# Load order, a third v buffer, early identity matmuls and unrolled programs in a kernel of linear attention and two MLPs

## The chip, the cores and the metric

The kernel runs on one core of a Trainium2 chip. The metric is device time in microseconds (us), from the start of an execution to its end; several executions are timed and the median is given. One further execution was taken with the hardware profiler; its rows are what this document reads. The core has a matrix engine (TensorE, PE in the rows; PEld is its weight load), a vector engine (VectorE, DVE), a scalar engine (ScalarE, ACT), GpSimd (POOL) and SyncE (SP), which here only issues DMAs. Each engine runs its own program in order and they meet at semaphores.

## The reference

Three stages in a row, all in float32:

```python
B, H, S, D = 2, 8, 768, 64
# 1: linear attention with a decaying state, per batch row and head
for t in range(S):
    state = gamma * state + k[:, :, t] outer v[:, :, t]
    y[:, :, t] = scale * (q[:, :, t] @ state)
x = y as [B*S, H*D] = [1536, 512]
# 2: MLP, d_ff = 2048
h = x @ w_in;  x = (max(h, 0) + alpha * min(h, 0)) @ w_out
# 3: MLP with a rational activation, d_ff = 2048
h = x @ w2_in; g = (a0 + a1 h + a2 h^2 + a3 h^3) / (1 + |b0||h| + |b1| h^2 + 1e-6)
out = g @ w2_out
```

## The kernel before

The attention is computed in chunks of 128 tokens. Six chunks of two batch rows make 12 units; unit u is chunk u // 2 of row u % 2. A unit needs three tiles of 128 tokens by 512 (all heads), 256 KB each in pieces of 256 bytes: q, k and v. VectorE multiplies q and k by a table of decays (`scale`, L425). TensorE then does five things per unit: it transposes the scaled q and k against an identity (`transposes`, L687), multiplies them to scores (`scores`, L698), forms this unit's share of the state (`key_values`, L712, with v), the part of the output that comes from the old state (L724, from unit 2 on) and the part from the masked scores and v (L732; both in `outputs`). ScalarE copies the transposes, the state and the outputs out of PSUM (L281, L298, L285), VectorE masks the scores (`mask_scores`, L433) and takes the low part of the output (`y_lo`, L448). The matrix products of the MLPs are made of high and low parts, three products for one.

TensorE's order in the attention: transposes, scores and key_values of unit 0, transposes of unit 1; then for each unit u `outputs(u)`, `key_values(u+1)`, `scores(u+1)`, `transposes(u+2)`. Units 2 to 7 run in a loop of two units per turn (`Fori`), the rest is written out. VectorE's order at the start: scale of units 0 and 1, then a wait for `decay_step`, one small multiply (L466) and five small multiplies that make the decay tables of all chunks (L442), then the mask of unit 0, scale of unit 2, and so on.

SyncE issues the loads in this order: `token_decay`, q, k and v of unit 0, q and k of unit 1, `decay_step`, four weight tiles of the first MLP (blocks 0 and 1 of w_in and w_out, `load_in` L189 and `load_out` L195), q and k of unit 2, v of unit 1 (L183), then q and k of unit u with v of unit u - 1. q, k and v have two buffers each. q and k of unit u wait until those of unit u - 2 are scaled (`scaled`); v of unit u waits until the outputs of unit u - 2 are done (`y_done`). ScalarE issues three small loads at its start: `alpha_sb` (2048 separate elements of four bytes), `a_sb` and `b_sb`, which only the MLPs read. GpSimd makes the identity and the mask, and splits each weight tile into its high and low part (L623, L626) as it lands.

After the attention the first MLP follows: `first_product` (L749, L752, L753), an activation on VectorE, `second_product` (L807). The first two `first_product` calls stand before and after `outputs` of the last unit. VectorE and ScalarE wait for the three small loads only here.

Of the kernel before, what the change touches and what calls it, by code (L numbers as in the profile page):

```python
# [31 lines left out]
P = 128  # L32
HIGH_BLOCKS = 6
LAG = 3


def build(nc, q, k, v, w1_in, w1_out, alpha, w2_in, w2_out, a, b, decay, out):
# [18 lines left out]
    with ExitStack() as ctx:  # L56
# [3 lines left out]
        def sem(name):  # L60
            return ctx.enter_context(nc.semaphore(name))


        with ExitStack() as att:
            def ab(name, shape):
                return att.enter_context(nc.sbuf_tensor(name, shape, F32))

            raw_q = ab("raw_q", [P, 2, DM])
            raw_k = ab("raw_k", [P, 2, DM])
            vt = ab("vt", [P, 2, DM])  # L70
            qs = ab("qs", [P, 2, DM])
# [56 lines left out]
        one_made = sem("one_made")  # L128
        q_loaded = [sem(f"q_loaded{i}") for i in range(2)]
        k_loaded = [sem(f"k_loaded{i}") for i in range(2)]  # L130
        v_loaded = [sem(f"v_loaded{i}") for i in range(2)]
        w_loaded = [sem(f"w_loaded{i}") for i in range(4)]
        table_made = sem("table_made")
        step_made = sem("step_made")
# [37 lines left out]

        @block.sync
        def _(sp):
            def load_qk(c, r):

                for src, dst, loaded in ((q, raw_q, q_loaded), (k, raw_k, k_loaded)):
                    sp.dma_start(dst[:, r, :].rearrange("p (h d) -> p h d", d=D),  # L178
                                 src[r, :, bass.ds(c * P, P), :].rearrange("h s d -> s h d")
                                 ).then_inc(loaded[r], 16)  # L180

            def load_v(c, r):
                sp.dma_start(vt[:, r, :].rearrange("p (h d) -> p h d", d=D),  # L183
                             v[r, :, bass.ds(c * P, P), :].rearrange("h s d -> s h d")
                             ).then_inc(v_loaded[r], 16)

            def load_in(w_in, f, slot):

# [4 lines left out]
            def load_out(w_out, f, slot):  # L193

                sp.dma_start(staged[:, slot + 1, :], w_out[bass.ds(f * P, P), :]  # L195
                             ).then_inc(w_loaded[slot + 1], 16)

            sp.dma_start(token_decay[:, :], decay[:, 0:2 * H]).then_inc(decay_loaded, 16)
            load_qk(0, 0)
            load_v(0, 0)  # L200
            load_qk(0, 1)

            sp.wait_ge(decay_loaded, 16)
            sp.dma_start(decay_step[:, :], decay[P - 1:P, 0:2 * H].to_broadcast([P, 2 * H])
                         ).then_inc(decay_loaded, 16)
            for r in range(2):
                load_in(w1_in, r, 2 * r)
                load_out(w1_out, r, 2 * r)

            def load_chunk(c, first=False):  # L210

                for r in range(2):

                    sp.wait_ge(scaled, 4 * c + (2 * r - 2))
                    load_qk(c, r)
                    if not (first and r == 0):

                        sp.wait_ge(y_done, 2 * c + (r - 2))
                    load_v(c + (r - 1), 1 - r)
            load_chunk(1, first=True)  # L220
            with sp.Fori(2, CHUNKS) as c:
                load_chunk(c)
            sp.wait_ge(y_done, UNITS - 2)
            load_v(CHUNKS - 1, 1)

            def load_rest(w_in, w_out, first, last, base):

# [39 lines left out]

        @block.scalar
        def _(act):
            act.dma_start(alpha_sb[:, :], alpha.rearrange("(f p) -> p f", p=P),  # L270
                          allow_slow_non_contiguous=True).then_inc(consts_loaded, 16)
            act.dma_start(a_sb[:, :], a.unsqueeze(0).to_broadcast([P, 4])
                          ).then_inc(consts_loaded, 16)
            act.dma_start(b_sb[:, :], b.unsqueeze(0).to_broadcast([P, 2])
                          ).then_inc(consts_loaded, 16)

            def evac_T(u, r):

# [23 lines left out]

            evac_T(0, 0)
            evac_T(1, 1)
            for u in range(2):
                copy_state(u, u)
                y_hi(u, u, u * S)
                evac_T(u + 2, u)
            with act.Fori(1, CHUNKS - 2) as c:
                for r in range(2):  # L310
                    copy_state(2 * c + r, r)
                    y_hi(2 * c + r, r, r * S + c * P)
                    evac_T(2 * c + (r + 2), r)
            for u in range(UNITS - 4, UNITS):
                if u + 2 < UNITS:
                    copy_state(u, u % 2)
                y_hi(u, u % 2, u % 2 * S + u // 2 * P)
                if u + 2 < UNITS:
                    evac_T(u + 2, u % 2)
# [97 lines left out]
        def _(dve):  # L417
# [54 lines left out]
            mask_scores(0, 0)  # L472
            dve.wait_ge(table_made, CHUNKS)
            scale_again(2, 1, 0)
            with dve.Fori(0, CHUNKS - 2) as c:
                for r in range(2):
                    y_lo(2 * c + r, r * S + c * P)
                    mask_scores(2 * c + (r + 1), 1 - r)
                    scale_again(2 * c + (r + 3), c + (r + 3) // 2, 1 - r)
            for u in range(UNITS - 4, UNITS):  # L480
                y_lo(u, u % 2 * S + u // 2 * P)
                if u + 1 < UNITS:
                    mask_scores(u + 1, (u + 1) % 2)
                if u + 3 < UNITS:
                    scale_again(u + 3, (u + 3) // 2, (u + 3) % 2)


            def g_rest(n, f):
                dve.wait_ge(g_hi_ready, n + 1)
# [192 lines left out]
        def _(pe):  # L682
# [17 lines left out]
                        if p == PAIRS - 1:  # L700
                            last.then_inc(scores_done, 1)

            def key_values(u, r, c):

                first = isinstance(u, int) and u < 2
                if not first:
                    pe.wait_ge(state_copied, u - 1)
                pe.wait_ge(v_loaded[r], 16 * c + 16)
                for p in range(PAIRS):
                    for j in range(2):  # L710
                        head = slice(p * P + j * D, p * P + (j + 1) * D)
                        last = nc.tensor.matmul(  # L712
                            kv_ps[r][j * D:(j + 1) * D, p * D:(p + 1) * D], ks[:, r, head],
                            vt[:, r, head], start=first and p == 0, stop=True, skip_group_check=True)
                last.then_inc(kv_done, 1)

            def outputs(u, r, c):
# [10 lines left out]
                pe.wait_ge(v_loaded[r], 16 * c + 16)  # L728
                for p in range(PAIRS):
                    cols = slice(p * P, (p + 1) * P)  # L730
                    for j in range(2):
                        last = nc.tensor.matmul(  # L732
                            y_ps[j * D:(j + 1) * D, cols], vt[:, r, p * P + j * D:p * P + (j + 1) * D],
                            probs[:, r, (j * PAIRS + p) * P:(j * PAIRS + p + 1) * P],
                            start=first and p == 0, stop=True, skip_group_check=True)
                last.then_inc(y_done, 1)
# [17 lines left out]
                last.then_inc(h_done, 1)  # L754

            pe.wait_ge(consts_made, 5)
            transposes(0, 0)
            scores(0, 0)
            key_values(0, 0, 0)
            transposes(1, 1)  # L760

            def chunk(c):

                for r in range(2):
                    outputs(2 * c + r, r, c)
                    key_values(2 * c + (r + 1), 1 - r, c + (r + 1) // 2)
                    scores(2 * c + (r + 1), 1 - r)
                    transposes(2 * c + (r + 2), r)
                    pe.wait_ge(x_lo_ready, 2 * c + (r + 1))

            chunk(0)
            with pe.Fori(1, CHUNKS - 2) as c:
                chunk(c)
            for u in range(UNITS - 4, UNITS):
# [4 lines left out]
                outputs(u, u % 2, u // 2)  # L779
                if u + 3 < UNITS:  # L780
                    key_values(u + 1, (u + 1) % 2, (u + 1) // 2)
                if u + 1 < UNITS:
                    scores(u + 1, (u + 1) % 2)
                if u + 2 < UNITS:
# [126 lines left out]
```

## Time and profile before

| what | us |
|---|---|
| median of 3 runs (594.26 to 594.92) | 594.5 |
| the profiled execution | 595.19 |
| its span, first to last instruction | 593.5 |
| TensorE busy within the span | 580.5 |

The profiled execution is 0.7 us above the median. 1.7 us of it lie outside the span. Rows with an `x` count give instructions; times in rows are from the start of the span. The granted clock of TensorE (`PEclk`) is 1.00 at 2.4 GHz and 0.50 at 1.2 GHz; ahead of its first recorded event it is shown as 1.00 whatever it was.

### The profile page before, as it was taken

The page shows a single profiled execution, that of the slowest core. Times are in us where ns is not written, and L with a number is a line of the kernel's source. Part 1 is how long each engine was busy: PE and PEld are TensorE (multiplying, and loading weights), DVE is VectorE, ACT ScalarE, POOL GpSimd, SP SyncE. Part 2 cuts the span into 40 slices and gives each one's busy share as a digit, 9 for nine tenths or more (in the row PEclk, how much of TensorE's full clock was granted, in tenths as well). Part 3 has the DMA queues.
Part 4 walks back from the last instruction along what each step waited for, and adds up shares of the span by engine and source line. Part 5 has one row for each costly group of instructions (what it writes and reads, how often), then busy time and mean ns, then how long its engine had stood idle before and what let it go on. Part 6 is the DMA issues. An engine that isn't in the chain of part 4 may idle for free.

```text
span 593.5 us, 8966 instructions
## 1 busy us (share of the span) xinstructions
PE 580.5 (98%) x3027; PEld 484.0 (82%) x3027; DVE 382.4 (64%) x373; ACT 250.7 (42%) x419; POOL 328.2 (55%) x281
## 2 busy tenths in 40 slices
PE   4899999999999999999999999999999999999997
PEld 4799888888888888888888888888888888888886
DVE  4577443433353434444332899998898889898985
ACT  2455211011021101210112767766866766776664
POOL 2400699990000000068888679987677677767673
PEclk9899999999999999999999999999999999999999
DMA  9987433330000000013333000000100000100001
GB/s 183 179 181 152 143 106 107 106 106 21 0 0 0 0 0 0 0 53 101 93 101 103 26 19 0 1 1 1 71 0 0 0 0 0 72 0 1 1 2 71
DMA packets 63480, 29.70 MB, mean 50 GB/s; under 512 B 41312, under 2 KB 57952, under 8 KB 63456
## 3 DMA queue, kind: packets, MB, share of 16 engines
q1 hardware_dynamic: 61104, 29.38, 19.3%
q10 hardware_dynamic: 2352, 0.01, 0.2%
q8 instruction: 13, 0.21, 0.1%
q14 instruction: 11, 0.09, 0.1%
HBM read 26.24 MB, written 3.15 MB: 50 GB/s over the span
## 4 chain that ended last, share of the span: by engine, by line
PE 96%; DMA 2%; SPq 1%; DVE 0%; ACT 0%; issue 0%
PE bank L807 44%; PE bank L749 15%; PE bank L753 15%; PE bank L752 15%; PE bank L698 2%; PE bank L732 2%; PE bank L687 2%; PE bank L724 2%; DMA vt<-in_v 1%; DMA raw_q<-in_q 1%; PE bank L712 1%; PE bank L826 1%; SPq L178 0%; SPq L183 0%; DVE x_lo L448 0%; DVE qs L425 0%
## 5 line engine op out<-in xcount | busy, mean ns | idle before, releaser
L541 DVE RECIPROCAL bank<-bank 128x512 f32<-128x512 f32 x47 | 158.2, 3366 | 1.6
L623 POOL TENSOR_TENSOR w_low<-staged,zero 128x512 f32 x40 | 41.7, 1041 | 178.4 <-PE bank L807 125.8
L331 ACT ACTIVATE g_hi<-bank 128x512 fp32r<-128x512 f32 x48 | 28.8, 599 | 218.7 <-PE bank L807 215.6
L749 PE MATMUL bank<-x_hi,w_low 128*128 (+1 forms) x240 | 93.7, 390 | 0.3 <-DVE x_lo L448 0.3
L752 PE MATMUL bank<-x_lo,w_low 128*128 (+1 forms) x240 | 93.4, 389 | 0.0
L753 PE MATMUL bank<-x_hi,w_low 128*128 (+1 forms) x240 | 93.4, 389 | 0.0
L490 DVE TENSOR_TENSOR g_lo<-bank,g_hi 128x512 fp32r<-128x512 f32 x48 | 33.2, 692 | 89.2 <-ACT g_hi L331 89.2
L658 POOL TENSOR_TENSOR g_lo<-g,g_hi 128x512 fp32r<-128x512 f32 x47 | 60.7, 1291 | 35.4 <-ACT g_hi L331 35.4
L807 PE MATMUL bank<-g_hi,w_low 128*128 128x512 f32 x240 | 78.8, 389 | 0.0
L646 POOL TENSOR_TENSOR upper<-upper,hsq 128x512 f32<-128x512 f32 x48 | 62.1, 1294 | 29.5 <-ACT upper L363 29.2
L807 PE MATMUL bank<-w_low,g_hi 128*128 128x512 f32 x240 | 73.9, 389 | 0.0
L498 DVE TENSOR_SCALAR upper<-bank,alpha_sb 128x512 f32<-128x512 f32 x48 | 36.0, 750 | 57.9 <-PE bank L753 57.9
L653 POOL TENSOR_TENSOR num<-upper,num 128x512 f32<-128x512 f32 x48 | 62.1, 1293 | 1.4 <-ACT num L373 1.4
L749 PE MATMUL bank<-x_hi,w_high 128*128 (+1 forms) x144 | 56.0, 389 | 0.0
L752 PE MATMUL bank<-x_lo,w_high 128*128 (+1 forms) x144 | 56.0, 389 | 0.0
L753 PE MATMUL bank<-x_hi,w_high 128*128 (+1 forms) x144 | 56.0, 389 | 0.0
L626 POOL TENSOR_TENSOR w_low<-staged,w_low 128x512 f32 x40 | 51.5, 1288 | 7.3 <-POOL w_low L623 7.3
L749 PEld LDWEIGHTS bank<-x_hi,w_low 128*128 128x128 f32 x240 | 45.0, 188 | 10.2 <-DVE x_lo L448 0.5
L753 PEld LDWEIGHTS bank<-x_hi,w_low 128*128 128x128 f32 x240 | 45.1, 188 | 9.4
L807 PEld LDWEIGHTS bank<-w_low,g_hi 128*128 128x128 f32 x240 | 45.1, 188 | 9.4
L807 PEld LDWEIGHTS bank<-g_hi,w_low 128*128 128x128 f32 x240 | 45.0, 188 | 9.4
L752 PEld LDWEIGHTS bank<-x_lo,w_low 128*128 128x128 f32 x240 | 45.0, 188 | 9.3
(80 smaller groups left out, 1018.3 us busy)
## 6 DMA issues: line engine op xcount, KB each, us to landing
staged<-in_moe_w_in SPq DMA_DIRECT2D x32, 256.0 KB, 2.6
staged<-in_moe_w_out SPq DMA_DIRECT2D x32, 256.0 KB, 2.6
raw_q<-in_q SPq DMA_DIRECT2D x12, 256.0 KB, 3.9
raw_k<-in_k SPq DMA_DIRECT2D x12, 256.0 KB, 4.6
vt<-in_v SPq DMA_DIRECT2D x12, 256.0 KB, 3.1
out<-staged SPq DMA_DIRECT2D x11, 256.0 KB, 2.2
out<-staged SPq DMA_DIRECT2D x2, 128.0 KB, 2.1
alpha_sb<-in_moe_alpha ACTq DMA_DIRECT2D x1, 8.0 KB, 4.3
```

The source lines that it names most:

```text
L490: nc.vector.tensor_tensor(g_lo[:, f % 2, :], g_ps[f % 2][:, :], g_hi[:, f % 2, :].bitcast(F32), ALU.subtract).then_inc(g_lo_ready, 1)
L498: nc.vector.tensor_scalar(upper[:, f % 2, :], ps, 0.0, alpha_sb[:, f % NF:f % NF + 1], ALU.min, ALU.mult).then_inc(dve_t, 1)
L541: nc.vector.reciprocal(den[:, :], den[:, :]).then_inc(dve_t, 1)
L623: pool.tensor_tensor(hi, src, zero[:, :].unsqueeze(1).to_broadcast([P, 1, HB]), ALU.add).then_inc(w_hi_made, 1)
L626: pool.tensor_tensor(lo, src, hi.bitcast(F32), ALU.subtract).then_inc(w_split, 1)
L646: pool.tensor_tensor(upper[:, f % 2, :], upper[:, f % 2, :], hsq[:, :], ALU.mult).then_inc(p_half, 1)
L653: pool.tensor_tensor(num[:, f % 2, :], upper[:, f % 2, :], num[:, f % 2, :], ALU.add).then_inc(p_made, 1)
L658: pool.tensor_tensor(g_lo[:, f % 2, :], g[:, :], g_hi[:, f % 2, :].bitcast(F32), ALU.subtract).then_inc(g_lo_ready, 1)
L749: mm = nc.tensor.matmul(ps, hi, xh, start=kc == 0, stop=False)
L752: nc.tensor.matmul(ps, hi, xl, start=False, stop=False)
L753: last = nc.tensor.matmul(ps, lo, xh, start=False, stop=kc == KC - 1)
L807: last = nc.tensor.matmul(acc_ps[m][:, :], lhsT, rhs, start=f == 0 and i == 0, stop=(close or f == NF - 1) and i == 2)
```

## The change

Six edits, all in the attention part and its loads.

- v has three buffers; v of unit u waits for the outputs of unit u - 3.
- ScalarE issues k of units 0 and 1 at its start instead of the three small loads. SyncE issues `token_decay`, q of units 0 and 1, v of units 0 and 1, `decay_step`, then q, k and v of unit 2, q and k of unit 3, and from there q and k of unit u with v of unit u - 1.
- The four weight tiles are issued between the attention's loads: w_in beside units 6 and 7, w_out beside units 8 and 9. `alpha`, `a` and `b` are issued by SyncE after the last v.
- TensorE multiplies the identity with itself ten times into a PSUM bank that is unused until unit 1, ahead of the first transposes.
- TensorE's prologue has the transposes of unit 1 ahead of the key_values of unit 0.
- The loops of the attention on SyncE, TensorE, VectorE and ScalarE are written out.

```diff
+WARM = 10
-            vt = ab("vt", [P, 2, DM])
+            vt = ab("vt", [P, 3, DM])
 ...
+            def load_qk(u):
+                sp.wait_ge(scaled, 2 * u - 2)
+                load(q, raw_q[:, u % 2, :], u).then_inc(q_loaded[u % 2], 16)
+                load(k, raw_k[:, u % 2, :], u).then_inc(k_loaded[u % 2], 16)
+            def load_v(u):
+                if u > 2:
+                    sp.wait_ge(y_done, u - 2)
+                load(v, vt[:, u % 3, :], u).then_inc(v_loaded[u % 3], 16)
 ...
             sp.dma_start(token_decay[:, :], decay[:, 0:2 * H]).then_inc(decay_loaded, 16)
-            load_qk(0, 0)
-            load_v(0, 0)
-            load_qk(0, 1)
+            for u in range(2):
+                load(q, raw_q[:, u, :], u).then_inc(q_loaded[u], 16)
+            for u in range(2):
+                load_v(u)
             sp.wait_ge(decay_loaded, 16)
             sp.dma_start(decay_step[:, :], decay[P - 1:P, 0:2 * H].to_broadcast([P, 2 * H])
                          ).then_inc(decay_loaded, 16)
-            for r in range(2):
-                load_in(w1_in, r, 2 * r)
-                load_out(w1_out, r, 2 * r)
 ...
+            load_qk(2)
+            load_v(2)
+            load_qk(3)
+            for u in range(4, UNITS):
+                load_qk(u)
+                load_v(u - 1)
+                if 6 <= u < 8:
+                    load_in(w1_in, u - 6, 2 * (u - 6))
+                elif 8 <= u < 10:
+                    load_out(w1_out, u - 8, 2 * (u - 8))
+            load_v(UNITS - 1)
+            sp.dma_start(alpha_sb[:, :], alpha.rearrange("(f p) -> p f", p=P),
+                         allow_slow_non_contiguous=True).then_inc(consts_loaded, 16)
+            sp.dma_start(a_sb[:, :], a.unsqueeze(0).to_broadcast([P, 4])).then_inc(consts_loaded, 16)
+            sp.dma_start(b_sb[:, :], b.unsqueeze(0).to_broadcast([P, 2])).then_inc(consts_loaded, 16)
 ...
         def _(act):
-            act.dma_start(alpha_sb[:, :], alpha.rearrange("(f p) -> p f", p=P),
 ...
+            for u in range(2):
+                act.dma_start(raw_k[:, u, :].rearrange("p (h d) -> p h d", d=D),
+                              k[u, :, 0:P, :].rearrange("h s d -> s h d")).then_inc(k_loaded[u], 16)
 ...
-            with act.Fori(1, CHUNKS - 2) as c:
 ...
+            for u in range(UNITS):
                 if u + 2 < UNITS:
                     copy_state(u, u % 2)
 ...
             pe.wait_ge(consts_made, 5)
+            for _ in range(WARM):
+                nc.tensor.matmul(h_ps[0][:, 0:P], ident[:, :], ident[:, :], start=True, stop=True)
             transposes(0, 0)
             scores(0, 0)
-            key_values(0, 0, 0)
             transposes(1, 1)
 ...
-            chunk(0)
-            with pe.Fori(1, CHUNKS - 2) as c:
-                chunk(c)
-            for u in range(UNITS - 4, UNITS):
+            key_values(0, 0)
+            for u in range(UNITS):
```

The vector program's loop over chunks is replaced by `for u in range(UNITS)` in the same way.

## Rows read from the trace of the kernel before

**Rows 1.** The page: busy time by engine, and shares of the chain that ended last.
```profile
PE 580.5 (98%) x3027; PEld 484.0 (82%) x3027; DVE 382.4 (64%) x373; ACT 250.7 (42%) x419; POOL 328.2 (55%) x281
PE 96%; DMA 2%; SPq 1%; DVE 0%; ACT 0%; issue 0%
```

**Rows 2.** Busy time by stage: start and length, engines, PEclk, DMA share, GB/s.
```profile
0.00:23.55 23.55, 14.14 (x126) 11.83 (x128) 10.58 (x22) 6.48 (x12) 10.24 (x17) 0.93 1.07 191
23.55:59.53 35.98, 35.98 (x515) 33.33 (x510) 25.28 (x40) 19.79 (x41) 0.00 (x0) 1.00 0.77 162
69.95:593.50 523.55, 520.32 (x2296) 430.14 (x2295) 342.77 (x305) 222.13 (x363) 312.62 (x260) 1.00 0.11 34
```

**Rows 3.** The chain in order of time, first 75 us: start, us, what.
```profile
3.95 5.35 DMA raw_q<-in_q
...
11.82 6.28 DMA vt<-in_v
...
18.84 1.79 PE bank L698 x16
...
22.53 1.02 PE bank L732 x16
23.55 0.46 PE bank L712 x16
24.02 1.09 PE bank L698 x16
25.11 1.02 PE bank L687 x8
26.13 0.89 PE bank L724 x8
27.02 1.02 PE bank L732 x16
28.05 0.46 PE bank L712 x16
...
58.50 1.02 PE bank L732 x16
```

**Rows 4.** Timeline of the first 23 us: start, busy us, engine, line [idle before, releaser].
```profile
1.27 0.42 SPq L178 DMA_DIRECT2D raw_q<-in_q  x1
5.63 0.69 DVE L425 TENSOR_TENSOR qs<-raw_q,bank 128x512 f32<-128x512 f32 x1 [2.65 <-DMA raw_q<-in_q]
9.33 0.69 DVE L425 TENSOR_TENSOR qs<-raw_q,bank 128x512 f32<-128x512 f32 x1 [1.55 <-DMA raw_q<-in_q]
11.21 0.17 DVE L466 TENSOR_SCALAR decay_step<-decay_step 128x8 f32<-128x8 f32 x1 [0.19 <-DMA decay_step<-in_decay]
12.37 1.28 DVE L433 TENSOR_TENSOR probs<-bank,mask 128x512 f32<-128x512 f32 x2
16.93 0.69 DVE L425 TENSOR_TENSOR ks<-raw_k,bank 128x512 f32<-128x512 f32 x1 [0.42 <-DMA raw_k<-in_k]
18.15 0.69 PE L712 MATMUL bank<-vt,ks 128*64 128x64 f32 x16 [1.98 <-DMA vt<-in_v]
```

**Rows 5.** Timeline of TensorE, 8 to 23 us, same columns.
```profile
9.63 2.08 PE L698 MATMUL bank<-qT,kT 64*128 64x128 f32 x16 [0.69 <-ACT kT L281]
11.64 1.12 PE L712 MATMUL bank<-vt,ks 128*64 128x64 f32 x16
12.69 1.12 PE L687 MATMUL bank<-ident,qs 128*128 128x128 f32 x4
14.59 1.58 PE L732 MATMUL bank<-probs,vt 128*64 128x128 f32 x16
```

**Rows 6.** Busy time of TensorE alone in chosen stretches: start:end, length, busy, PEclk, DMA share, GB/s.
```profile
9.63:16.17 6.54, 6.54 (x56) 1.00 1.10 254
16.17:18.15 1.98, 0.00 (x0) 1.00 1.36 219
19.10:22.40 3.30, 3.30 (x24) 0.50 1.33 222
22.50:63.50 41.00, 41.00 (x579) 1.00 0.76 163
```

**Rows 7.** DMA queues in the first 30 us: packets, MB, share of 16 engines.
```profile
q10 hardware_dynamic: 2352, 0.01, 4.3%
q8 instruction: 1, 0.02, 0.3%
```

**Rows 8.** The page: an instruction queue over the span, packets, MB, share.
```profile
q8 instruction: 13, 0.21, 0.1%
```

**Rows 9.** The page: the two instructions of a weight split on GpSimd.
```profile
L623 POOL TENSOR_TENSOR w_low<-staged,zero 128x512 f32 x40 | 41.7, 1041 | 178.4 <-PE bank L807 125.8
L626 POOL TENSOR_TENSOR w_low<-staged,w_low 128x512 f32 x40 | 51.5, 1288 | 7.3 <-POOL w_low L623 7.3
```

More of the change, by code:

```diff
@@ L130, in build @@
         k_loaded = [sem(f"k_loaded{i}") for i in range(2)]
-        v_loaded = [sem(f"v_loaded{i}") for i in range(2)]
+        v_loaded = [sem(f"v_loaded{i}") for i in range(3)]
         w_loaded = [sem(f"w_loaded{i}") for i in range(4)]
@@ L174, in _, with load @@
         def _(sp):
[L175 to L185, printed above, removed]
+            def load(src, dst, u):
+                return sp.dma_start(dst.rearrange("p (h d) -> p h d", d=D),
+                                    src[u % 2, :, u // 2 * P:(u // 2 + 1) * P, :].rearrange("h s d -> s h d"))
+            def load_qk(u):
[6 more added lines that the diff above has]
+                load(v, vt[:, u % 3, :], u).then_inc(v_loaded[u % 3], 16)
             def load_in(w_in, f, slot):
@@ L205, in _ @@
                          ).then_inc(decay_loaded, 16)
-            for r in range(2):
-                load_in(w1_in, r, 2 * r)
-                load_out(w1_out, r, 2 * r)
[L210 to L224, printed above, removed]
+            load_qk(2)
[13 more added lines that the diff above has]
+            sp.dma_start(b_sb[:, :], b.unsqueeze(0).to_broadcast([P, 2])).then_inc(consts_loaded, 16)
             def load_rest(w_in, w_out, first, last, base):
@@ L269, in _ @@
         def _(act):
-            act.dma_start(alpha_sb[:, :], alpha.rearrange("(f p) -> p f", p=P),
[L271 to L275, printed above, removed]
+            for u in range(2):
+                act.dma_start(raw_k[:, u, :].rearrange("p (h d) -> p h d", d=D),
+                              k[u, :, 0:P, :].rearrange("h s d -> s h d")).then_inc(k_loaded[u], 16)
             def evac_T(u, r):
@@ L304, in _ @@
             evac_T(1, 1)
[L305 to L308, printed above, removed]
-            with act.Fori(1, CHUNKS - 2) as c:
[L310 to L313, printed above, removed]
-            for u in range(UNITS - 4, UNITS):
+            for u in range(UNITS):
                 if u + 2 < UNITS:
@@ L474, in _ @@
             scale_again(2, 1, 0)
[L475 to L480, printed above, removed]
+            for u in range(UNITS):
                 y_lo(u, u % 2 * S + u // 2 * P)
@@ L701, in scores, with key_values @@
                             last.then_inc(scores_done, 1)
-            def key_values(u, r, c):
+            def key_values(u, r):
                 first = isinstance(u, int) and u < 2
@@ L707, in key_values @@
                     pe.wait_ge(state_copied, u - 1)
-                pe.wait_ge(v_loaded[r], 16 * c + 16)
+                pe.wait_ge(v_loaded[u % 3], 16 * (u // 3) + 16)
                 for p in range(PAIRS):
@@ L713, in key_values, with outputs @@
                             kv_ps[r][j * D:(j + 1) * D, p * D:(p + 1) * D], ks[:, r, head],
-                            vt[:, r, head], start=first and p == 0, stop=True, skip_group_check=True)
+                            vt[:, u % 3, head], start=first and p == 0, stop=True, skip_group_check=True)
                 last.then_inc(kv_done, 1)
-            def outputs(u, r, c):
+            def outputs(u, r):
                 first = isinstance(u, int) and u < 2
@@ L727, in outputs @@
                 pe.wait_ge(probs_ready, 2 * u + 2)
-                pe.wait_ge(v_loaded[r], 16 * c + 16)
+                pe.wait_ge(v_loaded[u % 3], 16 * (u // 3) + 16)
                 for p in range(PAIRS):
@@ L732, in outputs @@
                         last = nc.tensor.matmul(
-                            y_ps[j * D:(j + 1) * D, cols], vt[:, r, p * P + j * D:p * P + (j + 1) * D],
+                            y_ps[j * D:(j + 1) * D, cols], vt[:, u % 3, p * P + j * D:p * P + (j + 1) * D],
                             probs[:, r, (j * PAIRS + p) * P:(j * PAIRS + p + 1) * P],
@@ L756, in _ @@
             pe.wait_ge(consts_made, 5)
+            for _ in range(WARM):
+                nc.tensor.matmul(h_ps[0][:, 0:P], ident[:, :], ident[:, :], start=True, stop=True)
             transposes(0, 0)
             scores(0, 0)
-            key_values(0, 0, 0)
             transposes(1, 1)
[L762 to L769, printed above, removed]
-            chunk(0)
-            with pe.Fori(1, CHUNKS - 2) as c:
-                chunk(c)
-            for u in range(UNITS - 4, UNITS):
+            key_values(0, 0)
+            for u in range(UNITS):
                 if u == UNITS - 1:
@@ L778, in _ @@
                     first_product(0, 0, hand_over=True)
-                outputs(u, u % 2, u // 2)
+                outputs(u, u % 2)
                 if u + 3 < UNITS:
-                    key_values(u + 1, (u + 1) % 2, (u + 1) // 2)
+                    key_values(u + 1, (u + 1) % 2)
                 if u + 1 < UNITS:
```

## The prediction

> **What bounds the kernel now.** I read the page's busy times and chain first. TensorE is busy for 580.5 of 593.5 us and holds 96% of the chain; the rest of the chain is almost only DMA [rows 1]. The windows by stage then say where TensorE is not busy: behind the attention it misses 3.2 of 523.6 us, between 23.55 and 59.53 nothing, but in the first 23.55 us it is busy for 14.14 only [rows 2]. So the change, which touches the attention and its loads, can win in the first 23.55 us and can lose anywhere.
>
> Within the attention the chain shows the pitch of a unit: outputs of unit 1 end at 23.55, those of unit 2 at 28.05, and the units go on like that to the end at 59.52 of unit 9's, 8 units in 35.98 us, 4.50 each. The pieces 0.46, 1.09, 1.02, 0.89 and 1.02 add up to 4.48, so nothing but TensorE stands in a unit's time [rows 3]. I therefore measure the change at one point: **the end of the outputs of unit 1, now 23.55.** Whatever is won there is won at the end, if the 4.50 per unit and the MLPs stay.
>
> What stands on the chain ahead of it is a load of q and a load of v [rows 3]. The v of unit 1 is issued behind four weight tiles and q and k of unit 2 and lands at 18.15, after TensorE has waited 1.98 us for it [rows 4]. The clock adds to it: the transposes at 12.69 take 1.9 us for the two halves (12.69 to 14.59), against 1.02 later; scores take 2.0 (9.63 to 11.64) against 1.09; this is the 1.2 GHz level, though the column shows 1.00 there, ahead of its first event [rows 3, 5]. After TensorE had been busy from 9.63 to 16.17 without a gap, key_values at 18.15 ran in 0.69, at full level; after the gap of 1.98 us the clock fell again and was 0.50 from 19.1 to 22.4; from 22.5 on it stays full [rows 4, 6].
>
> **The change part by part.** *Loads at the start.* One tile of q, k or v lands every 1.1 to 1.2 us when the queue is full: from 16.93 (k of unit 2) to 18.15 (v of unit 1) are 1.22, and from 5.63 to 9.33 three tiles (k, v, q) land, 1.23 each [rows 4]. Before, `decay_step` stands behind five such tiles and VectorE has it at 11.21. After, it stands behind six (v of unit 1 has moved ahead): plus 1.2. The small loads leave the start: their queue takes 4.3% of 30 us, 1.3 us of all engines [rows 7]: minus 1.3. The k tile goes out on ScalarE's queue at the very start, where the first tile now goes out at 1.27, behind `token_decay`; I credit 0.4. Sum: 11.21 + 1.2 - 1.3 - 0.4 = **10.7**. The bounds are 12.4 (only the extra tile counts) and 9.5 (the extra tile costs nothing). I take the middle, since both rows are from this very stretch.
>
> The Trainium skill (DMA: Bandwidth & Descriptors, "Issuing engines are not separate DMA queues") speaks against a gain from the second issuer: DMAs of all issuers interleave on the same 16 engines, and only issue time is saved. Two queues at twice the rate would take 0.6 us off each of six tiles and put `decay_step` at 7.1; by the rule it stays at the sum above, which counts issue time alone, and no row here shows two full queues at once.
>
> *The mask of unit 0.* It is queued on VectorE behind the five table multiplies, which wait for `decay_step`: it began 1.16 us after 11.21 and takes 1.28 [rows 4]. After: 10.7 + 1.16 + 1.28 = 13.1. This is what is late next once v of unit 1 is early: a queue of VectorE, not a tile. Scale of units 0 and 1 lies ahead of that wait and is not touched by it.
>
> *Ten identity matmuls.* No row shows one. Lower bound: a transpose of the same size, 4 in about 0.95 at the low level, 2.4 us in all [rows 5]. Upper bound: the products of the state with q, four full 128 by 128 by 128 products in 0.89 at the full level, 0.45 each at half, 4.5 in all [rows 3]. I take 4.5, the same kind of product. They begin near 2 us, when the identity is made, and end at 6.5. The scaled q of unit 0 exists at 6.3 before [rows 4] and somewhat earlier after, so at most 1 us of them is in the way of the transposes, and that cover is the wait for `decay_step`: even all at the low level transposes end at 8.4, copies at 9.1 and scores at 11.1, ahead of the mask's start at 11.9. Cost nothing; if `decay_step` came before 9.9 they would cost up to 1 us.
>
> *Transposes of unit 1 ahead of key_values of unit 0.* At the low level these end at 11.1 + 1.9 + 0.95 = 13.95, at the full level near 10.5, both as work that TensorE did anyway. Before, the transposes stood between mask and outputs (12.69 to 14.59) [rows 5]. Their place is now beside the mask.
>
> *From there to the point.* Full level: outputs 13.1 to 14.1 (1.02), key_values to 14.6 (0.46; v of unit 1 landed ahead of `decay_step`), scores to 15.7 (1.09), mask of unit 1 to 17.1 (from the end of scores at 25.11 to outputs at 27.02 there are 1.91, but the transposes and the state product stand between; the mask itself takes 1.28 and I add 0.1), outputs to 18.1 [rows 3, 4]. Transposes of unit 2 fit beside the mask: scale of unit 2 follows the first mask, at 13.1 to 14.5, if q and k of unit 2 are there; two more tiles behind `decay_step` are 10.7 + 2.4 = 13.1. Gain 23.55 - 18.1 = **5.4**.
>
> *The clock.* TensorE is busy from 2 to about 10, then waits for the mask until 13.1. Before, a gap of 1.98 us was enough to lose the full level [rows 6]. I therefore take it that the level falls again in this gap of some 2.5 us (or never rose). The price: outputs at 1.55 for 1.02 and key_values at 0.95 for 0.46, 1.0 us [rows 3, 5], with scores again at full level or a part of them at half. **Gain 5.4 - 1.0 - 0.1 = 4.3.**
>
> The Trainium skill has a rule on this (TensorE: Matmul & The Clock Gate, Part 4): transposes do not count as busy time for the clock. By it the identity matmuls would be followed by silence as far as the clock is concerned, and the level would be low until outputs of unit 0. The row speaks against it: transposes fill 1.9 of the 6.54 us that ended with the full level [rows 5, 6]. In time: scores, transposes and key_values then end at 13.95, outputs run to 15.5, and with full level from there key_values end at 16.0, scores at 17.1, the mask at 18.4, outputs at 19.4: a gain of 4.1, close to what I take anyhow.
>
> *Third v buffer and the later weights.* Four weight tiles (1 MB) leave the start and lie beside units 6 to 9. Three tiles at 1.2 plus one weight tile of at most 1.2 are 4.8 per unit against a pitch of 4.50, 1.2 us too much over four units. q and k are issued when unit u - 2 is scaled, two pitches ahead of their use, and v now after unit u - 3, 9.0 us ahead for 1.2 of debt; so the debt is covered. Without that cover it costs 1.2. The splits on GpSimd (four times 1.04 and 1.29 us [rows 9]) lie where GpSimd now does nothing [rows 2], and are needed only after unit 10. `alpha` and the others are issued three units (13.5 us) ahead of their use and delay the next weight tiles by 1.3; v of unit 11 goes out a unit earlier, which more than pays. Nothing.
>
> *Unrolling.* A unit's pitch has no share of a loop, so nothing is to be won; four more units of code are to be read by TensorE. The page has 13 packets of its size in that instruction queue over the span and one in the first 30 us, 1.4 us long by its share [rows 7, 8]. Unit 8 on is straight code already and runs at the same pitch. Lower bound nothing, upper bound two or three more packets all in the open, 1.4 to 3 us each. I take nothing.
>
> Sum on the profiled execution: 595.19 - 4.3 = 590.9. It is 0.7 above the median, so **590.2** against 594.5.
>
> **The rivals.** *The clock stays full* through the gap: 5.4 us, 589.1. For it: TensorE has more behind it than it had at 16.17. Against it: the gap is longer than the one of 1.98 us that lost the level.
> *The loads do not come earlier*, `decay_step` at 12.4: mask, outputs and the rest move by 1.7, a gain of 2.6, 591.9. For it: nothing shows that two issuers share without loss. Against it: 1.3 us of small packets are gone from the queue.
> *Loads become the bound of the units 6 to 9*: with the uncovered 1.2 us and the late loads together the gain is 1.4 or less, 593.1 to 594. Against it is the DMA share of 0.77 in that stretch [rows 2].
> *Slower: reading straight code.* TensorE, ScalarE and VectorE all read four more units of new code while tiles fill the queues. If TensorE stands still for each of three packets for 1.4 us and for the same again before it arrives, 8.4 us are lost, net 4.1, 598.6. It decides from 1.8 us lost per packet on (3 x 1.8 is more than 4.3 plus 1.2). Against it: units 8 to 11 and the MLPs are straight code and show no idle time [rows 2, 3].
>
> **How the numbers follow.** Low level for part of unit 1, as summed: 0.52. Full level: 0.22. Loads late: 0.12. Loads the bound of units 6 to 9: 0.06. Code: 0.08. The range from 587.9 (full level and `decay_step` at 9.5, the earlier end) to 592.7 leaves out the last two and little of the first ones. What a measurement of this kernel can tell from no change is 0.2%, 1.2 us, so faster means under 593.3. Faster 0.85 (the first three less a little), same 0.06, slower 0.09.
>
> **What would show it.** Right: outputs of unit 1 end between 18 and 19.5; VectorE's first wait for DMA behind unit 1's scale is for `decay_step`, near 10.7; unit pitch 4.50 as before; no wait for v; the MLP shifted as a block. The clock column should show a full stretch early and 0.50 around 13 to 16. Wrong: the first mask waits for scores and not for the tables; TensorE idle inside units 3 to 11; the first weights late for the first product.

## The result

| | median us | executions | ratio of the means to the kernel before, 95% interval |
|---|---|---|---|
| kernel before, beside the changed one | 594.71 | 594.26 to 594.98 | |
| changed kernel | **589.90** | 589.83 to 591.33 | 0.9926 (0.9910 to 0.9941) |
| changed kernel once more, on another chip | 589.82 | 589.77 to 589.91 | 0.9889 (0.9874 to 0.9904) |

The change makes the kernel 4.8 us faster on the chip of the prediction, which named 590.2. The changed kernel repeats to 0.1 us from chip to chip; the kernel before had medians of 596.4, 595.6 and 595.4 in the three later groups of runs, so ratios are best compared within a group.

The profiled execution of the changed kernel took 589.96 us with a span of 588.2. The busy time of TensorE by stage, the same stages as in [rows 2], cut where outputs of unit 1, of unit 9 and of unit 11 end (start and length, engines, PEclk, DMA share, GB/s):

```profile
0.00:18.37 18.37, 13.71 (x147) 12.36 (x149) 10.30 (x22) 6.50 (x12) 1.12 (x9) 1.00 1.03 191
18.37:54.34 35.97, 35.97 (x514) 33.32 (x509) 25.39 (x40) 19.51 (x40) 9.18 (x8) 1.00 0.95 198
64.76:588.20 523.44, 520.29 (x2295) 430.11 (x2295) 342.75 (x305) 221.70 (x363) 310.81 (x259) 1.00 0.11 33
```

The second and third stage are as long as before, 35.97 and 523.44 us. All of the gain between the two profiled executions lies in the first: outputs of unit 1 end at 18.37 instead of 23.55, 5.2 us earlier. GpSimd's weight splits have moved from the first stage to the second, and the DMA share there has risen from 0.77 to 0.95 without a wait of TensorE.

The chain of the first 19 us has a new link. Start, us, what:

```profile
6.60 4.08 DMA decay_step<-in_decay
...
10.71 0.18 DVE decay_step L457
...
12.47 0.69 DVE probs L424
...
14.76 1.09 PE bank L683 x16
15.86 1.02 PE bank L672 x8
...
17.28 1.09 PE bank L717 x16
```

The load of v is gone from it. What is late now is `decay_step`, then five table multiplies and the mask behind them on VectorE. From 13.21 on TensorE runs at the full level: scores take 1.09 and transposes 1.02, where [rows 3, 5] had 1.79 and 1.9. On the engines this reads (start, busy us, engine, line [idle before, releaser]):

```profile
2.02 4.63 PE L743 MATMUL bank<-ident 128*128 128x128 f32 x20 [2.02 <-POOL mask L581]
6.13 0.69 DVE L416 TENSOR_TENSOR qs<-raw_q,bank 128x512 f32<-128x512 f32 x1 [3.29 <-DMA raw_q<-in_q]
9.13 1.16 PE L683 MATMUL bank<-qT,kT 64*128 64x128 f32 x16 [0.74 <-ACT kT L281]
...
11.24 0.69 PE L697 MATMUL bank<-vt,ks 128*64 128x64 f32 x16
11.87 1.28 DVE L424 TENSOR_TENSOR probs<-bank,mask 128x512 f32<-128x512 f32 x2
13.21 1.09 PE L717 MATMUL bank<-probs,vt 128*64 128x128 f32 x16 [1.27 <-DVE probs L424]
```

The identity products ended at 6.65, when the first scaled q was nearly there. TensorE's last wait ahead of the outputs is 1.27 us long, not the 2.5 forecast, and scores had run at the full level already (1.16, against 2.08 in [rows 5]).

### The profile page after: what moved, and what is told of

It reads as the page before. It is cut to its first block, busy times and chain, and to the rows that moved or that the text cites. A ratio compares the mean times of both kernels' runs of the same rounds, so it can differ in the third digit from the quotient of the medians.

```text
span 588.2 us, 8827 instructions
## 1 busy us (share of the span) xinstructions
PE 580.1 (99%) x3047; PEld 484.5 (82%) x3047; DVE 382.2 (65%) x373; ACT 250.0 (42%) x419; POOL 328.0 (56%) x281
## 4 chain that ended last, share of the span: by engine, by line
PE 97%; SPq 1%; DMA 1%; DVE 0%; issue 0%; ACT 0%; DVEq 0%
PE bank L782 44%; PE bank L734 15%; PE bank L738 15%; PE bank L737 15%; PE bank L717 2%; PE bank L683 2%; PE bank L672 2%; PE bank L709 2%; SPq L177 1%; PE bank L697 1%; DMA decay_step<-in_decay 1%; PE bank L801 1%; DVE probs L424 0%; DVE bank L433 0%; DVE x_lo L439 0%
```

## The experiments

Twelve kernels ran in three groups, each beside the kernel before on the same chip. Times are medians. The changed kernel itself ran in the first of these groups only (with the kernels of the small loads, of k on SyncE and without identity products). Where the others are compared with it, the comparison goes from chip to chip; its two medians, on two chips, are 0.1 us apart.

### The changed kernel again

No edit.

> The changed kernel again, so that the others of this group stand beside it on the same chip. Expected by every theory: 589.9 us, 4.8 under the kernel before. The clock column tells more: if the low level in the wait for the first mask is a matter of chance, its mean stays at 0.999 to 1.000 in most executions and one with 0.997 is about 1.4 us longer.

Measured: 589.82 us, four executions within 0.14 us, all with a mean clock of 1.0. Of the eight executions in both groups one, with a mean clock of 0.997, took 591.33, 1.4 to 1.6 above the rest. In the profiled one outputs of unit 1 ended at 18.17, and the first mask was waited for longer, with the full level left in place:

```profile
13.01 1.09 PE L717 MATMUL bank<-probs,vt 128*64 128x128 f32 x16 [1.82 <-DVE probs L424]
```

The two profiled executions show no low level behind that wait. The one longer execution was not profiled, so where it lost its time is not shown.

### Without the identity products

```diff
-WARM = 10
+WARM = 0
```

> The changed kernel without the ten identity products; nothing else differs. Theory A (the tables behind decay_step set the first mask, the clock sets what follows): transposes of unit 0 begin at the same 6.9 us, but run at the low level to 8.8, scores to 11.5, transposes of unit 1 to 13.4 and key_values of unit 0 to 14.3, so outputs of unit 0 begin at 14.3 instead of 13.2 and part of them is slow: outputs of unit 1 end at 19.5 to 20.0 instead of 18.4, time 591.0 to 591.5. Rival B (the identity products bring most of the gain): 593 or more. Rival C (they do nothing, the mask waits anyway): 589.9.

Measured: 590.99 us, 1.2 over the changed kernel of the same group: theory A, at its lower end. TensorE's timeline:

```profile
6.76 1.09 PE L672 MATMUL bank<-ident,qs 128*128 128x128 f32 x4 [6.76 <-DVE qs L416]
9.38 2.08 PE L683 MATMUL bank<-qT,kT 64*128 64x128 f32 x16 [0.69 <-ACT kT L281]
...
13.29 1.12 PE L697 MATMUL bank<-vt,ks 128*64 128x64 f32 x16
14.20 1.36 PE L717 MATMUL bank<-probs,vt 128*64 128x128 f32 x16
```

All up to key_values runs at half level (scores 2.08, key_values 1.12), and outputs begin at 14.20, where the prediction's sum at the low level had 13.95. The outputs of unit 0 take 1.36 and those of unit 1 1.09, so the full level comes within the first of them, after TensorE has been busy without a gap from 9.38 on.

### The identity products alone, in the kernel before

```diff
             pe.wait_ge(consts_made, 5)
+            for _ in range(10):
+                nc.tensor.matmul(h_ps[0][:, 0:P], ident[:, :], ident[:, :], start=True, stop=True)
             transposes(0, 0)
```

> The kernel before with one edit: the ten identity products ahead of the first transposes. Theory A (while v of unit 1 lands at 18.1, all that TensorE does faster ahead of it ends in the same wait, and the gap takes the clock down again): the time of the kernel before on this chip, within 0.7 us. Rival (the early full level stays and speeds up the scores and transposes of units 1 and 2): 1.5 us or more faster.

Measured: 595.84 against 595.36, ratio 1.0005 (0.9996 to 1.0014): nothing, theory A. The rows show both halves of the reason. Scores and outputs of unit 0 were fast, and then the same v was late:

```profile
8.56 1.16 PE L698 MATMUL bank<-qT,kT 64*128 64x128 f32 x16 [0.69 <-ACT kT L281]
...
14.01 1.09 PE L732 MATMUL bank<-probs,vt 128*64 128x128 f32 x16 [2.27 <-DVE probs L433]
18.33 1.12 PE L712 MATMUL bank<-vt,ks 128*64 128x64 f32 x16 [3.23 <-DMA vt<-in_v]
```

With TensorE idle for 3.23 us the full level that it had was lost (key_values 1.12 instead of 0.69). The same ten products are worth 1.2 us where the v is early and nothing where it is late.

### The small loads at the start again

The changed kernel with `alpha`, `a` and `b` issued by ScalarE behind its two k tiles:

```diff
 @block.sync
-            sp.dma_start(alpha_sb[:, :], alpha.rearrange("(f p) -> p f", p=P),
 ...
 @block.scalar (behind the loop that issues k)
+            act.dma_start(alpha_sb[:, :], alpha.rearrange("(f p) -> p f", p=P),
 ...
```

> The changed kernel with alpha, a and b issued by ScalarE again, right behind its two k tiles, instead of by SyncE at the end of the attention. Theory A, with the term of the prediction (1.3 us of all engines for the 2048 small pieces): decay_step lands at 12.0 instead of 10.7, outputs of unit 1 end 1.3 later, 591.2 us. Rival (the small pieces go beside the tiles and take nothing): decay_step at 10.7, 589.9.

Measured: 591.86 us, 2.0 over the changed kernel; the profiled execution (591.36) has 1.6 of it:

```profile
3.22 4.44 ACTq L274 DMA_DIRECT2D a_sb<-in_moe_a  x1
8.17 1.28 ACT L281 ACT_TABLE_LOAD   x1 [8.17 <-issue]
10.60 1.16 PE L683 MATMUL bank<-qT,kT 64*128 64x128 f32 x16 [2.65 <-ACT kT L281]
12.12 0.17 DVE L457 TENSOR_SCALAR decay_step<-decay_step 128x8 f32<-128x8 f32 x1 [2.33 <-DMA decay_step<-in_decay]
14.62 1.09 PE L717 MATMUL bank<-probs,vt 128*64 128x128 f32 x16 [1.21 <-DVE probs L424]
```

`decay_step` is at 12.12 instead of 10.51 in the changed kernel of this group: 1.6 us for a term estimated at 1.3 (here the small loads are issued behind two k tiles; in the kernel before they were ScalarE's first). Something else was not foreseen: the issue of `a` holds ScalarE's queue for 4.44 us, so the first copy of transposes waits and TensorE with it, 2.65 us. In the profiled execution this costs nothing, since TensorE still waits 1.21 us for the first mask. In the other four the mean clock was 0.993 to 0.997, and they are longer (591.62 to 592.54); none of them was profiled, so that this gap cost them the level is a guess.

### k on SyncE

```diff
 @block.scalar
-            for u in range(2):
-                act.dma_start(raw_k[:, u, :].rearrange("p (h d) -> p h d", d=D),
-                              k[u, :, 0:P, :].rearrange("h s d -> s h d")).then_inc(k_loaded[u], 16)
 @block.sync
             for u in range(2):
                 load(q, raw_q[:, u, :], u).then_inc(q_loaded[u], 16)
+                load(k, raw_k[:, u, :], u).then_inc(k_loaded[u], 16)
```

> The changed kernel with k of units 0 and 1 issued by SyncE behind the q of the same unit, ScalarE issues nothing. Theory A (one set of DMA engines; a second issuer only saves time of issue, credited with 0.4 us): decay_step at 11.1, 590.3 us. Rival (two queues carry more than one): decay_step at 12 or later, 591.2 or more. Second rival (nothing): 589.9.

Measured: 590.27 us, 0.45 over the changed kernel, `decay_step` at 10.98 instead of 10.51: theory A, the credit of 0.4. Here the second issuer brought 0.45 us, about the time that SyncE took to issue one of the first tiles (0.42 and 0.57 us), and nothing like the 3.6 us of two queues at twice the rate. The rule that the prediction took from the Trainium skill (DMA: Bandwidth & Descriptors, "Issuing engines are not separate DMA queues") agrees with it.

### The weights at the start again

The changed kernel with the four weight tiles between `decay_step` and q of unit 2, not between the later loads:

```diff
+            for r in range(2):
+                load_in(w1_in, r, 2 * r)
+                load_out(w1_out, r, 2 * r)
             load_qk(2)
 ...
-                if 6 <= u < 8:
-                    load_in(w1_in, u - 6, 2 * (u - 6))
-                elif 8 <= u < 10:
-                    load_out(w1_out, u - 8, 2 * (u - 8))
```

> The changed kernel with the four weight tiles back at the start, behind decay_step and ahead of q and k of unit 2. Theory A (v of unit 1 is now ahead of the weights; what the weights delay is q and k of unit 2 by 3.3 us): scale of unit 2 ends near 17.4 instead of 14.3, transposes of unit 2 end at 18.4 instead of 16.9, outputs of unit 1 at 19.5 instead of 18.3, and q, k and v of units 3 and 4 are late as well: 591 to 592.5. Rival (moving the weights is what the gain comes from): 594 or more. Second rival (the tiles of unit 2 are early enough anyway): 589.9.

Measured: 591.27 us, 1.4 over the changed kernel: theory A. Outputs of unit 1 begin at 18.54 instead of 17.1 to 17.3, because q and k of unit 2 come late to VectorE and hold up the mask of unit 1 behind them:

```profile
14.88 0.69 DVE L415 TENSOR_TENSOR qs<-raw_q,bank 128x512 f32<-128x512 f32 x1 [2.18 <-DMA raw_q<-in_q]
15.96 0.69 DVE L415 TENSOR_TENSOR ks<-raw_k,bank 128x512 f32<-128x512 f32 x1 [0.38 <-DMA raw_k<-in_k]
17.16 1.28 DVE L423 TENSOR_TENSOR probs<-bank,mask 128x512 f32<-128x512 f32 x2
18.54 1.09 PE L716 MATMUL bank<-probs,vt 128*64 128x128 f32 x16 [1.19 <-issue]
```

### The weights later, alone, in the kernel before

```diff
-            for r in range(2):
-                load_in(w1_in, r, 2 * r)
-                load_out(w1_out, r, 2 * r)
 ...
             load_chunk(1, first=True)
-            with sp.Fori(2, CHUNKS) as c:
+            with sp.Fori(2, 3) as c:
                 load_chunk(c)
+            for r in range(2):
+                load_in(w1_in, r, 2 * r)
+            load_chunk(3)
+            for r in range(2):
+                load_out(w1_out, r, 2 * r)
+            with sp.Fori(4, CHUNKS) as c:
+                load_chunk(c)
```

> The kernel before with one edit: the four weight tiles are issued behind the loads of chunk 2 (w_in) and of chunk 3 (w_out) instead of ahead of q and k of unit 2. Theory A: v of unit 1 lands four tiles of 0.8 us earlier, at 15; TensorE then has no gap behind outputs of unit 0 (16.2), key_values begin 1.9 earlier and the clock doesn't fall again, which saves another 1.6 on scores and transposes: outputs of unit 1 end at 20.0, 591.0 us. Rival (the clock falls all the same): 592.5. Second rival (this edit is the whole gain): 589.9.

Measured: 592.1 us against 595.55, ratio 0.9943 (0.9925 to 0.9961): 3.4 us. That is the gain of theory A (23.55 less 20.0), though the 591.0 that it named was missed by 1.1, as much as the kernel before lies above its 594.5 in this group. Up to unit 1 it went as expected, outputs of unit 1 from 18.84 to 19.93. Not foreseen were two waits of TensorE for v in the profiled execution (engine, line, releaser: us, times, longest).

```profile
PE bank L715 <- DMA vt<-in_v: 1.1, 2, 0.8
```

Units 2 and 5 begin their outputs 4.98 and 5.55 after the unit ahead of them instead of 4.50, 1.5 us in all. The longer wait, 0.8 us, is for a v that SyncE issues behind two weight tiles; it goes out at 29.45, when the outputs of two units before are done, and its issue takes 2.13:

```profile
25.56 0.95 SPq L189 DMA_DIRECT2D staged<-in_moe_w_in  x2
29.45 2.13 SPq L183 DMA_DIRECT2D vt<-in_v  x1
```

Ahead of the other v, of unit 2, stands no weight tile. The profiled execution (593.05) is the longest of the five, 0.95 above their median, so the median can hold only a part of these 1.5 us.

### Three buffers, but the wait of two

```diff
-                if u > 2:
-                    sp.wait_ge(y_done, u - 2)
+                if u > 1:
+                    sp.wait_ge(y_done, u - 1)
 ...
             load_qk(2)
-            load_v(2)
             load_qk(3)
+            load_v(2)
```

> The changed kernel in which v of unit u waits for the outputs of unit u - 2, as with two buffers (v of unit 2 is issued behind q and k of unit 3, so that its wait holds up no tile). Theory A (the pitch of 4.50 us leaves room for three tiles and a weight tile): no wait of TensorE for v, 589.9 us, at most 0.3 more. Rival (the third buffer covers the weight tiles beside units 6 to 9): TensorE waits for v there, up to 1.2 us in all, 591.1.

Measured: 591.33 us (590.51 to 592.39), 1.4 to 1.5 over the two medians of the changed kernel: the rival, in size, but only a third of it in its place. In the profiled execution (591.58) a wait for v beside the weight tiles stretched one unit by 0.5 us. The larger part lies later, in TensorE's waits from 58 to 120 us:

```profile
PE bank L734 <- POOL w_low L611: 1.1, 1, 1.1
```

and in SyncE's timeline of this kernel and then of the changed one:

```profile
50.17 4.86 SPq L177 DMA_DIRECT2D vt<-in_v  x2
55.08 0.58 SPq L224 DMA_DIRECT2D alpha_sb<-in_moe_alpha  x1
58.60 0.40 SPq L194 DMA_DIRECT2D staged<-in_moe_w_in  x1
```

```profile
45.99 4.27 SPq L177 DMA_DIRECT2D vt<-in_v  x2
50.30 1.01 SPq L224 DMA_DIRECT2D alpha_sb<-in_moe_alpha  x1
54.01 0.40 SPq L194 DMA_DIRECT2D staged<-in_moe_w_in  x1
```

With the later wait the last v leaves a unit later, and `alpha` and the first weights of the rest queue behind it: w_in of block 2 goes out at 58.60 instead of 54.01 and its split is 1.1 us late for the third product.

### Unrolling alone

The kernel before with the loops of the attention written out on four engines; on TensorE:

```diff
-            chunk(0)
-            with pe.Fori(1, CHUNKS - 2) as c:
-                chunk(c)
-            for u in range(UNITS - 4, UNITS):
+            for u in range(UNITS):
```

> The kernel before with one edit: the loops of the attention on SyncE, ScalarE, VectorE and TensorE are written out. Theory A (a unit's pitch holds no loop cost, and code is read ahead): the same time as the kernel before on this chip, within 0.5 us, and the pitch from unit 2 on stays 4.50. Rival (code that is read once stops the engines): 2 us or more slower, with idle time of TensorE inside units 3 to 11. Second rival (loop turns cost something): faster by over 1 us.

Measured: 595.76 against 595.36, ratio 1.0002 (0.9992 to 1.0012): nothing, theory A. The instruction queue has two more packets than in [rows 8], where the prediction had bounded them by two or three, and none stops TensorE:

```profile
q8 instruction: 15, 0.25, 0.2%
```

Outputs of the units keep the 4.50 in its timeline, but for one of 4.55.

### decay_step ahead of everything

The changed kernel with `decay_step` behind `token_decay`, on a semaphore of its own; in the second kernel VectorE also multiplies the tables ahead of the scale of unit 0.

```diff
             sp.dma_start(token_decay[:, :], decay[:, 0:2 * H]).then_inc(decay_loaded, 16)
+            sp.dma_start(decay_step[:, :], decay[P - 1:P, 0:2 * H].to_broadcast([P, 2 * H])
+                         ).then_inc(step_loaded, 16)
```

> The changed kernel with the load of decay_step right behind token_decay, ahead of all tiles, on a semaphore of its own; VectorE's order is the same. Theory A (the tables behind decay_step set the first mask): decay_step is there at 5, the tables follow scale of unit 1 at 9.5 and end at 10.9, the first mask begins 1.0 earlier, outputs of unit 1 end at 17.4, 588.9 us. Rival (the first mask is not what limits; q and k tiles come 0.3 later and that counts): 590.2.

> As the one with decay_step first, and VectorE multiplies the tables ahead of the scale of unit 0, where it waits for q anyway. Theory A: the first mask begins when scores of unit 0 end, 10.2, and ends at 11.5; then key_values of unit 0 on TensorE are last, 11.9; outputs of unit 0 begin at 11.9 instead of 13.2: 588.6 us, and TensorE has no gap there in which the clock could fall. Rival (the wait for decay_step ahead of the scale costs as much as it brings): 589.9 or more.

Measured: 592.1 and 592.2 us, 2.3 and 2.4 slower than the changed kernel instead of 1.0 and 1.3 faster. Both theories named the wrong price: neither had the size of what an 8 KB load takes from the tile behind it. The first of the two:

```profile
1.74 1.05 SPq L178 DMA_DIRECT2D raw_q<-in_q  x2
...
7.51 0.69 DVE L416 TENSOR_TENSOR qs<-raw_q,bank 128x512 f32<-128x512 f32 x1 [4.67 <-DMA raw_q<-in_q]
...
10.90 2.08 PE L683 MATMUL bank<-qT,kT 64*128 64x128 f32 x16 [0.69 <-ACT kT L281]
...
15.46 1.04 PE L717 MATMUL bank<-probs,vt 128*64 128x128 f32 x16
```

q of unit 0 is there at 7.51 instead of 6.13; 0.47 of this is that SyncE issues it at 1.74 instead of 1.27. TensorE, done with the identity products, is idle for 2.38 us, and from there the half level is in the record. Busy time of TensorE and the granted clock in that stretch of the same kernel (start:end, length, busy, PEclk, DMA share, GB/s):

```profile
5.88:8.25 2.37, 0.00 (x0) 1.00 1.21 208
8.40:15.10 6.70, 6.01 (x38) 0.50 1.16 214
```

Outputs of unit 0 begin at 15.46 instead of 13.21. The clock has nearly all of that: in the changed kernel TensorE's work from the first transposes (6.88) to the end of key_values (11.93) took 5.05 us, and begun at 8.26 it would have ended at 13.31, an estimate. So a load that is 1.4 us in the way cost 2.3, since the gap took the clock with it. In the second kernel the gap is 2.00 us; the first transposes behind it are still at the full level (0.66 for four), the scores are not (2.08).

### decay_step behind the q tiles

```diff
             for u in range(2):
                 load(q, raw_q[:, u, :], u).then_inc(q_loaded[u], 16)
+            sp.dma_start(decay_step[:, :], decay[P - 1:P, 0:2 * H].to_broadcast([P, 2 * H])
+                         ).then_inc(step_loaded, 16)
             for u in range(2):
                 load_v(u)
-            sp.wait_ge(decay_loaded, 16)
-            sp.dma_start(decay_step[:, :], decay[P - 1:P, 0:2 * H].to_broadcast([P, 2 * H])
-                         ).then_inc(decay_loaded, 16)
```

> The changed kernel with decay_step issued on a semaphore of its own behind the q tiles of units 0 and 1 and ahead of the two v tiles; nothing else differs. Theory A (decay_step holds up the first mask, but no tile may be held up for it): q and k of units 0 and 1 land as in the changed kernel (q at 6.1), decay_step at 8.5 to 9.2, the first mask begins at 10.3 to 10.9 instead of 11.7 to 11.9, outputs of unit 1 end 1.0 to 1.4 earlier, 588.5 to 588.9 us. Rival (q and k of unit 2, or v, are late next and take it back): 589.5 to 590.

Measured: **588.35 us**, four executions within 0.14 us, ratio 0.9876 (0.9861 to 0.9891): theory A, 1.5 us faster than the changed kernel. Nobody waits for `decay_step`, and the outputs follow key_values without a gap:

```profile
6.09 0.69 DVE L416 TENSOR_TENSOR qs<-raw_q,bank 128x512 f32<-128x512 f32 x1 [3.21 <-DMA raw_q<-in_q]
9.12 0.17 DVE L457 TENSOR_SCALAR decay_step<-decay_step 128x8 f32<-128x8 f32 x1
10.28 1.28 DVE L424 TENSOR_TENSOR probs<-bank,mask 128x512 f32<-128x512 f32 x2
10.89 0.69 PE L697 MATMUL bank<-vt,ks 128*64 128x64 f32 x16
11.61 1.09 PE L717 MATMUL bank<-probs,vt 128*64 128x128 f32 x16
15.68 1.09 PE L717 MATMUL bank<-probs,vt 128*64 128x128 f32 x16 [0.40 <-issue]
```

q is where it was (6.09), and outputs of unit 1 begin at 15.68 instead of 17.28. This settles what bounds the changed kernel's start: the place of `decay_step` among the loads.

## Why the prediction was right, and where not

**The point and the pitch** held. The gain is at the end of outputs of unit 1 and is kept to the last instruction: 5.18 us there, 5.23 between the two profiled executions.

**The loads.** The sum for `decay_step` gave 10.7 and the profiles show 10.71 and 10.51. The credit for ScalarE's issue measured 0.45 (forecast 0.4) and the small loads 1.6 (1.3). The third term, 1.2 for one more tile ahead of it, no run took by itself; with the two measured terms some 1.4 to 1.6 are left for it, an estimate.

**The mask as next bound** held: it began at 11.87 (11.86 forecast). That `decay_step`, not v, is next is shown by the kernel with its load ahead of v, which takes 1.5 us more out of the same place.

**The clock is the step that failed.** The prediction took it that the level falls again in a gap of some 2.5 us ahead of the outputs of unit 0, and subtracted 1.0 for it, with another 0.1 for which it gives no reason. The gap was 1.27: the first q came at 6.13 (5.70 in the other profiled execution), later than the 5.63 of before and not earlier as the prediction had it, and transposes, scores and key_values kept TensorE busy to 11.9, not to 10.5. The clock stayed full behind the gap (columns as in the last table of this kind):

```profile
11.93:13.20 1.27, 0.00 (x0) 1.00 1.35 220
13.20:58.40 45.20, 44.80 (x634) 1.00 0.94 199
```

The sign that the prediction named, 0.50 around 13 to 16, is not there. The length of the gap is only a part of the error. The step was the inference that a gap of 1.98 us had lost the level, so a longer one would: the other profiled execution kept the full level through 1.82 us, and the kernels with identity products alone and with early small loads through 2.27 and 2.65. What decides it instead stays open. So the rival "the clock stays full" is what happened in both profiled executions, and five of the other six are within 0.1 us of these. Its gain of 5.4 compares with 5.2 measured. The one execution with a lower mean clock was 1.4 longer, not far from the price of the other case, but no profile shows that it lost its time there.

**Why the number came out so close all the same** is luck: a second error ran against the first. The prediction took 0.7 off for the profiled execution of before lying above its median; the profiled execution of the changed kernel lies on its median (589.96 and 589.90). On profiled executions the forecast was 590.9 and the measurement 589.96, 0.9 too little gain; the 0.7 covered most of that.

**The identity products** were costed at nothing, under the cover of the wait for `decay_step`. They ended at 6.65 (forecast 6.5) and brought 1.2 us. The prediction gave them no gain of their own: its main case had the clock low behind them, and what they bring, scores and key_values of unit 0 at the full level, it counted only in the rival with the full clock.

**The later weights and the third buffer** were costed at nothing with the cover named, two pitches for v. That holds: the changed kernel shows no wait for v. With the tighter wait it costs 1.4 to 1.5 us. The prediction had priced the missing cover at 1.2, and at the units 6 to 9; in that kernel 0.5 us lay there and 1.1 behind the attention, at the first weight split. This bears out the prediction's sentence that the earlier last v "more than pays" for `alpha`: with the last v a unit later, the weights behind `alpha` were late.

**Unrolling** cost and brought nothing, as forecast. In the rival on reading code one sum is off: 3 times 1.8 is 5.4, not more than the 5.5 that it is set against. Nothing else hangs on it.

The rule on transposes and the clock that the prediction took from the Trainium skill (TensorE: Matmul & The Clock Gate, Part 4) stays open here: in no run were transposes alone what TensorE did ahead of a change of the level. The kernel without identity products reached the full level after a busy stretch of which 1.9 us are transposes, as [rows 5, 6] had it.

Not taken apart: the order of transposes of unit 1 and key_values of unit 0, and the early place of the v of unit 1, which no run undid alone.

## What to carry to other kernels

A prologue is a queue of loads: write down in which order the tiles are first used, small ones included, and put each load where it delays nothing that is used earlier; one 8 KB load was worth 1.5 us in one place and cost 2.3 in another. Parts of such a change are not a sum: the identity products bring 1.2 us or nothing, and weights moved to later bring 3.4 us alone, but where v of unit 1 is early already, moving them back costs only 1.4. Price a gap of TensorE by what runs behind it at half level, give both cases a chance, and read from the rows behind a gap whether the level was lost; one gap that lost it is not a rule.

## What the runs showed of the hardware that was not expected

- The length of a gap of TensorE alone doesn't decide whether the full level is lost. Work right behind gaps of 1.27 and 1.82 us (the changed kernel, twice profiled), 2.27 (identity products alone) and 2.65 (early small loads) ran at the full level and so did what followed without a gap. Gaps of 1.98 [rows 6], 2.00, 2.38 and 3.23 us were followed by the half level.
- The fall need not lie in the gap. After 1.98 us key_values still took 0.69, and the scores behind them 1.79 [rows 3, 4]. In the kernel with the loops written out the wait for v was 3.92 us, and the same two read:

```profile
18.54 0.69 PE L698 MATMUL bank<-vt,ks 128*64 128x64 f32 x16 [3.92 <-DMA vt<-in_v]
19.16 2.08 PE L684 MATMUL bank<-qT,kT 64*128 64x128 f32 x16
```

- `decay_step`, 8 KB as 128 copies of one row, delayed the first q tile by 1.4 us when it was issued ahead of it (6.13 to 7.51). A third of that is the 0.47 us by which SyncE issued q later; the rest, 0.9 us, is not far from what a tile of 256 KB takes (1.1 to 1.2).
- Issuing one of the MLPs' small loads behind `alpha` held ScalarE's queue for 4.44 us, and with it the copies that TensorE needed.
